# Masking attention scores on TensorE, with the softmax read straight from PSUM

**Profile.** One profiled execution on the slowest core, in us unless ns is written; L12 is line 12 of the kernel. 1 busy time (PEld: TensorE's weight loads), 2 busy tenths in 40 slices (PEclk: granted clock), 3 DMA queues, 4 the chain that ended last, 5 costly groups with the idle time before them and its releaser, 6 DMA issues.

```text
span 1075.7 us, 17989 instructions
## 1 busy us (share of the span) xinstructions
PE 1006.1 (94%) x5702; PEld 891.8 (83%) x5703; DVE 489.5 (46%) x782; ACT 402.6 (37%) x1026; POOL 257.1 (24%) x248
## 2 busy tenths in 40 slices
PE   7889998745999999999998699999999999999998
PEld 6778887634888888888886599999999999999997
DVE  3656669889162462662701463333333333333323
ACT  4545554313555555555544222212212212222111
POOL 1111111628363664666521200000000000000000
PEclk9955555777999999999999699999999999999999
DMA  8454343607342552652610310100000000000000
GB/s 209 103 131 114 97 108 110 204 5 266 125 156 84 189 178 95 198 204 76 195 59 30 98 49 13 38 11 21 29 10 20 29 10 20 29 0 0 30 1 30
DMA packets 95268, 90.73 MB, mean 84 GB/s; under 512 B 66240, under 2 KB 66240, under 8 KB 95232
## 3 DMA queue, kind: packets, MB, share of 16 engines
q1 hardware_dynamic: 84736, 67.68, 20.5%
q0 software_dynamic: 6896, 16.02, 5.0%
q10 hardware_dynamic: 3600, 6.57, 1.6%
HBM read 74.23 MB, written 16.00 MB: 84 GB/s over the span
## 4 chain that ended last, share of the span: by engine, by line
PE 86%; DVE 4%; issue 2%; ACT 2%; POOL 2%; SPq 2%; DMA 1%; ACTq 0%; POOLq 0%; DVEq 0%
PE ps L1580 28%; PE ps L1598 14%; PE ps L1493 13%; PE ps L1477 12%; PE ps L1353 4%; PE ps L1331 3%; PE ps L1510 3%; PE ps L1341 3%; PE ps L1309 2%; PE ps L1458 1%; SPq L379 1%; ACT probs L695 1%; PE ps L1553 1%; PE ps L1405 1%; POOL x_in L575 1%
## 5 line engine op out<-in xcount | busy, mean ns | idle before, releaser
L1580 PE MATMUL ps<-n_t,arena 128*128 (+1 forms) x1728 | 314.9, 337 | 0.9 <-ACT n_t L899 0.9
L1580 PEld LDWEIGHTS ps<-n_t,arena 128*128 128x128 f32 x1728 | 305.2, 189 | 7.4 <-ACT n_t L899 1.0
L1598 PE MATMUL ps<-arena,u_split 128*128 128x512 f32 x648 | 164.9, 399 | 0.9 <-DVE u_split L1242 0.9
L1056 DVE CAST arena<-stage 128x2048 fp32r<-128x2048 f32 x39 | 61.9, 1587 | 191.5 <-PE ps L1493 187.6
L1477 PE MATMUL ps<-arena,x_t 128*128 x600 | 145.8, 399 | 0.8 <-issue 0.8
L1493 PE MATMUL ps<-arena,h_t 128*128 x600 | 144.1, 396 | 1.8 <-ACT h_t L792 1.8
L1598 PEld LDWEIGHTS ps<-arena,u_split 128*128 128x128 f32 x648 | 118.7, 188 | 24.1 <-ACT u_split L883 1.3
L1235 DVE TENSOR_TENSOR act_u<-act_u,ps 128x384 f32<-128x384 f32 x72 | 40.0, 555 | 209.7 <-ACT act_u L872 209.3
L1477 PEld LDWEIGHTS ps<-arena,x_t 128*128 128x128 f32 x600 | 112.9, 192 | 24.0 <-issue 1.0
L1493 PEld LDWEIGHTS ps<-arena,h_t 128*128 128x128 f32 x600 | 112.0, 190 | 24.4 <-issue 1.9
L595 POOL TENSOR_TENSOR h_split<-h_raw,h_split 128x512 fp32r<-128x512 f32 x50 | 83.7, 1674 | 139.1 <-ACT h_split L782 138.0
(11 more groups left out here) (160 smaller groups left out, 1082.3 us busy)
## 6 DMA issues: line engine op xcount, KB each, us to landing
stage<-in_moe_w_dram SPq DMA_DIRECT2D x32, 1024.0 KB, 5.1
y_slots<-y_out ACTq DMA_DIRECT2D x25, 256.5 KB, 2.8
qk_in<-in_q_dram SPq DMA_DIRECT2D x48, 96.0 KB, 2.4
qk_in<-in_k_dram SPq DMA_DIRECT2D x48, 96.0 KB, 2.5
x_g<-x_rows SPq DMA_DIRECT2D x18, 256.0 KB, 2.9
out_dram<-o_buf SPq DMA_DIRECT2D x18, 256.0 KB, 2.1
v_in<-in_v_dram SPq DMA_DIRECT2D x24, 128.0 KB
stage<-in_moe_w_gate_dram SPq DMA_DIRECT2D x3, 1024.0 KB, 5.0
```

The costliest lines, as they stand in the source:

```text
L1056: dve.tensor_copy(high, stage[:, place, :]).then_inc(high_ready, 1)
L1580: last = mm_(ps[:, 2 * n + j % 2, 0:MT], arena[:, col:col + P], rows, start=cc == 0 and i == 0, stop=cc == KD - 1 and i == 2)
L1598: last = mm_(ps[:, 4 + t, :], u_split[:, j % 2, pa, t * P:(t + 1) * P], arena[:, at + pb * CH:at + pb * CH + 512], start=j == 0 and i == 0 ...
```

**Old kernel.**

| what | value |
|---|---|
| time, median of 3 runs | 1076.09 us |
| span of the profiled execution | 1075.7 us |
| TensorE busy | 1006.1 us (94%) |
| VectorE / ScalarE / GpSimd busy | 489.5 / 402.6 / 257.1 us |
| share of TensorE in the chain that ended last | 86% |
| granted TensorE clock in the 50 us from 100 us on | 0.50 |
| granted TensorE clock in the 50 us from 300 us on | 1.00 |

**Computes.**

```python
scores = scale * np.matmul(q, k.transpose(0, 1, 3, 2))
rel = pos[:, None] - pos[None, :]
mask_local = (rel >= 0) & (rel < 32)
mask_strided = (rel >= 0) & (pos[None, :] % 32 == pos[:, None] % 32)
scores = np.where(masks[None, :, :, :], scores, -1000000000.0)
attn = np.exp(scores - np.max(scores, axis=-1, keepdims=True))
attn = attn / (np.sum(attn, axis=-1, keepdims=True) + 1e-09)
x = np.matmul(attn, v)          # then _moe_ref(x), then _moe2_ref(x)
```

**Change tried.** The masks become bf16, and TensorE adds them into the scores' PSUM banks as the product of a bf16 identity and the mask, ahead of the score products, which accumulate on it. VectorE takes the row maximum from PSUM and scales it; ScalarE's exponentials read PSUM with the scale as a factor and keep no sums. The values get a 65th column of ones, so that the row sums come out of the value product, and VectorE inverts them from there. Scores are computed two units ahead instead of one, queries and keys are transposed eight ahead instead of seven, values have six buffers instead of four, and TensorE runs twelve products of ones before its first work.

```diff
-NEG = -1e9
+NEG = -1e9 / SCALE
+VB = 6
+LEAD = 8
+WARM = 12
+DV = DH + 1
...
-        v_in = a("v_in", [P, 4, HL * DH])
+        v_in = a("v_in", [P, VB, HL, DV])
...
-        FIRST_TILES = [[0, 1], [2, 3], [4, 5], [6, 7, 8]]
+        FIRST_TILES = [[0, 1], [2, 3], [4, 5, 6], [7, 8, 9]]
...
@@ sync @@
-                    sp.wait_ge(attn_ready, n - 3)
+                    sp.wait_ge(attn_ready, n - VB + 1)
...
-                    load_v(b_of(3), (j + 3) % UNITS, n0 + 3, wait=not (isinstance(n0, int) and n0 == 0))
+                    load_v(b_of(VB - 1), (j + VB - 1) % UNITS, n0 + VB - 1, wait=not (isinstance(n0, int) and n0 == 0))
...
@@ scalar, exps @@
                 if not first:
                     act.wait_ge(probsT_ready, n - 1)
-                    act.wait_ge(rinv_ready, n - 1)
                 for ch in range(HL):
-                    head = ch % 2 * 2 + ch // 2
-                    last = act.activation(probs[0:nq, r, ch, 0:nk], masked[0:nq, r, ch, 0:nk], ACT.Exp,
-                                          bias=neg_max[0:nq, r, ch:ch + 1],
-                                          accum_out=sums[0:nq, r, head:head + 1])
+                    at = ch % 2 * 2 * P
+                    last = act.activation(probs[0:nq, j % 2, ch, 0:nk],
+                                          ps[0:nq, 2 + 2 * (j % 2) + ch // 2, at:at + nk], ACT.Exp,
+                                          bias=neg_max[0:nq, j % 2, ch:ch + 1], scale=SCALE)
...
@@ vector @@
-                dve.scalar_tensor_tensor(masked[0:nq, r, :, 0:nk], src, SCALE,
-                                         mask[0:nq, 0:nk].unsqueeze(1).to_broadcast([nq, HL, nk]),
-                                         ALU.mult, ALU.add).then_inc(scores_masked, 1)
-                dve.wait_ge(scores_masked, n + 1)
-                dve.tensor_reduce(neg_max[0:nq, r, :], masked[0:nq, r, :, 0:nk], AX.X, ALU.max,
-                                  negate=True).then_inc(max_ready, 1)
+                dve.tensor_reduce(raw_max[0:nq, r, :], src, AX.X, ALU.max, negate=True).then_inc(raw_max_ready, 1)
+                dve.wait_ge(raw_max_ready, n + 1)
+                dve.tensor_scalar(neg_max[0:nq, r, :], raw_max[0:nq, r, :], SCALE, None, ALU.mult)\
+                   .then_inc(max_ready, 1)
...
             def normalise(j, n):
                 dve.wait_ge(attn_ready, n + 1)
+                heads = ps[0:nq, 7, 0:HL * DV].rearrange("p (h d) -> p h d", h=HL)
+                dve.tensor_scalar(sums[0:nq, r, :].unsqueeze(2), heads[:, :, DH:DV], 1e-9, None,
+                                  ALU.add).then_inc(sum_ready, 1)
+                dve.wait_ge(sum_ready, n + 1)
+                dve.reciprocal(rinv[0:nq, r, :], sums[0:nq, r, :]).then_inc(rinv_ready, 1)
                 dve.wait_ge(rinv_ready, n + 1)
...
             def attn_step(n, j, more=True):
                 if more:
-                    mask_max((j + 1) % UNITS, n + 1, first=isinstance(n, int) and n == 0)
-                inverse(j, n)
+                    row_max((j + 2) % UNITS, n + 2)
                 copy_probsT(j, n)
...
@@ tensor, scores @@
-                if not first:
-                    pe.wait_ge(scores_masked, n - 1)
+                if not (isinstance(n, int) and n < 2):
+                    pe.wait_ge(probs_ready, n - 1)
+                for half in range(2):
+                    both = ps[0:nq, 2 + 2 * (j % 2) + half, :].rearrange("p (c n) -> p c n", c=2)[:, :, 0:nk]
+                    mm_(both, ident_b[0:nq, 0:nq], mask[0:nq, 0:nk].unsqueeze(1).to_broadcast([nq, 2, nk]),
+                        start=True, stop=False)
...
                     last = mm_(ps[0:nq, 2 + 2 * (j % 2) + half, pair * 2 * P:pair * 2 * P + nk], qs, ks,
-                               start=True, stop=True)
+                               start=False, stop=pair == 1)
...
@@ tensor, weigh_values @@
-                    last = mm_(ps[0:nq, 7, head * DH:(head + 1) * DH], probs_t[0:nk, j % 2, ch, 0:nq],
-                               v_in[0:nk, j % 4, head * DH:(head + 1) * DH], start=True, stop=True)
+                    last = mm_(ps[0:nq, 7, head * DV:(head + 1) * DV], probs_t[0:nk, j % 2, ch, 0:nq],
+                               v_in[0:nk, j % VB, head, :], start=True, stop=True)
...
@@ tensor, attn_step @@
                 if more:
-                    scores((j + 1) % UNITS, n + 1, first=isinstance(n, int) and n == 0)
+                    scores((j + 2) % UNITS, n + 2)
                 transpose_probs(j, n)
...
+            pe.wait_ge(cst_dve, 1)
+            for _ in range(WARM):
+                mm_(ps[:, 7, :].rearrange("p (c n) -> p c n", c=4), ones[:, :],
+                    ones[:, :].unsqueeze(1).to_broadcast([P, 4, P]), start=True, stop=True)
             pe.wait_ge(cst, 1)
```

More of the change, by code:

```diff
@@ L104, in build @@
         ident_r = c("ident_r", [P, P], FP32R)
-        mask_first = c("mask_first", [P, P])
-        mask_local = c("mask_local", [P, P])
-        mask_stride = c("mask_stride", [P, P])
+        ident_b = c("ident_b", [P, P], BF16)
+        mask_first = c("mask_first", [P, P], BF16)
+        mask_local = c("mask_local", [P, P], BF16)
+        mask_stride = c("mask_stride", [P, P], BF16)
         gates = c("gates", [P, KD, 2 * E])
@@ L120, in build @@
         ids_now = c("ids_now", [P, 2, 1], U32)
+        raw_max = c("raw_max", [P, 2, HL])
         neg_max = c("neg_max", [P, 2, HL])
@@ L146, in build @@
         xg_split = a("xg_split", [P, MTT, 2, D], FP32R)
-        w = Region(WORK, END)
-        masked = w("masked", [P, 2, HL, P])
+        w = Region(WORK + 3 * HL * P * 4, END)
         probs = w("probs", [P, 2, HL, P])
@@ L229, in build @@
         qk_loaded = [sem(f"qk_loaded{i}") for i in range(QKB)]
-        v_loaded = [sem(f"v_loaded{i}") for i in range(4)]
+        v_loaded = [sem(f"v_loaded{i}") for i in range(VB)]
+        v_ones = sem("v_ones")
         qkT_ready = sem("qkT_ready")
@@ L233, in build @@
         scores_ready = sem("scores_ready")
-        scores_masked = sem("scores_masked")
+        ident_b_ready = sem("ident_b_ready")
+        raw_max_ready = sem("raw_max_ready")
         max_ready = sem("max_ready")
@@ L311, in v_target @@
             j = n % UNITS
-            count = sum(16 * (HL if i >= TILES else 1) for i in range(j % 4, j + 1, 4))
+            count = sum(16 * (HL if i >= TILES else 1) for i in range(j % VB, j + 1, VB))
             return count
-        V_BATCH = [sum(16 * (HL if i >= TILES else 1) for i in range(r, UNITS, 4)) for r in range(4)]
+        V_BATCH = [sum(16 * (HL if i >= TILES else 1) for i in range(r, UNITS, VB)) for r in range(VB)]
         def unit(j):
@@ L371, in load_v @@
                 if wait:
-                    sp.wait_ge(attn_ready, n - 3)
+                    sp.wait_ge(attn_ready, n - VB + 1)
                 if local:
-                    dst = v_in[:, j % 4, :].rearrange("p (h d) -> p h d", h=HL)
-                    sp.dma_start(dst, rows[0]).then_inc(v_loaded[j % 4], 16)
+                    sp.dma_start(v_in[:, j % VB, :, 0:DH], rows[0]).then_inc(v_loaded[j % VB], 16)
                 else:
                     for h in range(HL):
-                        sp.dma_start(v_in[0:nk, j % 4, h * DH:(h + 1) * DH], rows[h])\
-                          .then_inc(v_loaded[j % 4], 16)
+                        sp.dma_start(v_in[0:nk, j % VB, h, 0:DH], rows[h]).then_inc(v_loaded[j % VB], 16)
             def chunk(place, src, before=None):
@@ L401, in _ @@
                 load_qk(ONE(0), w, w, wait=False)
-                if w < 3:
+                if w < VB - 1:
                     load_v(ONE(0), w, w, wait=False)
@@ L439, in rows_stored @@
                     sp.wait_ge(x_stored[i], 16 * batches * UNITS // 2)
-            for j in range(1, UNITS - 3):
+            for j in range(1, UNITS - VB + 1):
                 loads(lambda o: ONE(B - 1), (B - 1) * UNITS + j, j, qk=False)
@@ L664, in _ @@
             act.wait_ge(cst, 1)
+            act.activation(ident_b[:, :], ident[:, :], ACT.Copy).then_inc(ident_b_ready, 1)
             act.activation(ident_r[:, :], ident[:, :], ACT.Copy).then_inc(cst_act, 1)
@@ L686, in exps @@
                 _, _, nq, nk, _ = unit(j)
-                r = j % 2
                 act.wait_ge(max_ready, n + 1)
@@ L703, in attn_step @@
                 if tile:
-                    copy_qkT((j + 7) % UNITS, n + 7, first=isinstance(n, int) and n + 7 < UNITS)
+                    copy_qkT((j + LEAD) % UNITS, n + LEAD, first=isinstance(n, int) and n + LEAD < UNITS)
             for w in FIRST_TILES[0] + FIRST_TILES[1]:
@@ L712, in _ @@
                     copy_qkT(w, w, first=True)
-            for j in range(2, 5):
+            for j in range(2, 4):
                 attn_step(j, j)
             with act.Fori(0, B - 1) as b:
-                for j in range(5, UNITS + 5):
+                for j in range(4, UNITS + 4):
                     n = b * UNITS + j
                     attn_step(n, j % UNITS)
```

(65 more changed lines are left out.)

**Estimate beforehand.** The prediction took TensorE at the half clock to bound attention, with sync-queue loads as second bound. About 12 us from the full clock and 3 us from first-batch warming were to come off, giving 1061 us, range 1045 to 1091.

**Effect.** Change in run time: +1.4%.

The changed kernel took 1091.25 us (median of 4 runs, 1090.25 to 1091.87), against 1075.82 us of the kernel before: ratio 1.0142, interval 1.0127 to 1.0157, a loss of 15.4 us. Almost all of it arose in the attention stage. VectorE began its last normalisation at 196.5 us before and at 211.4 us after, 14.9 us later; from there to the end both profiled executions needed the same (1075.7 - 196.5 = 879.2 us, 1090.2 - 211.4 = 878.8 us).

The account below looks back on a forecast made before the run.

Parts of the forecast that it names:

- TensorE is the bound of attention, at the half clock: Attention stage, first 200 us: TensorE alone fills the chain between scores of successive local units, 3.77 us apart, at half clock.
- What VectorE and ScalarE lose is not on the chain there: Attention: VectorE's masking pass, ScalarE's accumulator reads and most score-to-probability latency come off, none on the half-clock chain.
- Two mask products cost about 0.45 us a unit, up to 20 us over 45 units, less 5 for stalls: Attention, TensorE: two added mask products a unit, say 0.45 us; up to 20 us over 45 units, less perhaps 5.
- Denser work on TensorE, more value buffers and a longer lead bring the full clock in a good part of the stage, at 2.5 us a unit: Attention: rarer idle gaps bring the full clock, about 2.5 us a unit; about 12 us gained in all.
- The first batch gains 3 us from warming: First batch of attention: 3 us more gained, because TensorE is warmed there.
- The sync queue sets a floor of 4.73 us for a strided unit: Attention loads: 4.73 us a strided unit, 1.7 a local one; a batch takes 38 us at best against 45.
- The other side: clock at half, mask products bare, about 1091 us: Attention: the clock stays at half, mask products lie bare on the chain, about 1091 us; slower given 0.27.

**Why the prediction was wrong.**

The measured time is 1091.25 us; 1061 us was predicted, with a range up to 1091, and "faster" was held likeliest. The main cause is the mask products: two more matmuls for each unit (one unit is four heads of 90 to 108 queries, 48 units in all) in the queue of the engine that was already full, 0.39 us a unit. With masking put back on VectorE and everything else of the change kept, the kernel took 1078.55 us, 12.7 us less than the changed one. With the mask products alone added to the old kernel, it took 1091.11 us. The step that failed is that denser work on TensorE would bring the full clock in a good part of the stage; the clock stayed at half from 60 to 200 us in the changed kernel's trace.

- *TensorE is the bound of attention, at the half clock.* Right. Its groups alone filled the chain, 3.80 us a unit on average before and 4.19 us after.
- *What VectorE and ScalarE lose is not on the chain there.* Right. They got 18 and 26 us lighter in sum; with VectorE masking again the unit was 3.79 us, the same as before. And the old kernel with mask products, which keeps all of VectorE's and ScalarE's work, took as long as the changed one, 1091.11 against 1091.25 us.
- *Two mask products cost about 0.45 us a unit, up to 20 us over 45 units, less 5 for stalls.* Right in kind, a little too high. A local unit's pair took 0.43 us on the chain, and the mean was 0.39 us (4.19 - 3.80); making each twice added the same again, to 4.57 us. The score products, from which the price was taken, take 0.14 us for each 128 columns (1.11 us for eight), the mask products 0.11. From the 12th to the 40th unit, 0.39 us a unit come to 10.7 of the 14.9 us. The Trainium skill, "TensorE: Matmul & The Clock Gate", section "Back-to-back issue gap", gives N / 1.2 ns as the gap from one matmul of N columns to the next at the half clock. An estimate from that figure is 213 ns for 256 columns. The trace agrees, with 0.43 us for two.
- *Denser work on TensorE, more value buffers and a longer lead bring the full clock in a good part of the stage, at 2.5 us a unit.* This is the step that failed. TensorE was 99% busy from 100 to 150 us, and the granted clock was 0.50; it was 98% busy at 0.50 before. With twice the mask products it was 99% busy from 60 to 180 us, at 0.50. That busy share was in plain sight before, beside the clock it did not raise, and should have capped the chance of this step. Two of the four runs with twice the mask products were 8 to 11 us shorter than the traced one, with a mean granted clock of 0.896 and 0.902 against 0.887, so a rise in some runs is likely there; what brings it stays open. The size was about right where the clock did rise: in one run of the old kernel with mask products it went up at 92.9 us, units took 2.7 us on average and 2.1 to 3.3 us each until about 124 us, and the whole run took 1076.44 us against 1090.92 to 1094.08 us of its other runs.
- *The first batch gains 3 us from warming.* It did at first: the second unit was normalised at 20.33 us instead of 23.06. But then TensorE waited 7.52 us for queries and keys, which came late behind the 2 MB of expert weights issued at that time, and went on at the half clock. At the 12th unit it stood 5.75 us behind (66.98 against 61.23). I had not looked for what a faster start would run into. Issuing those weights behind the third batch took 4.0 us off (1078.55 to 1074.59 us, with VectorE masking in both). Nor was the warm start there each time: in two traces of kernels with the twelve products of ones the full clock was gone at 11.5 us, behind a wait of 1.1 to 1.2 us for probabilities, and the second unit was normalised only at 24.6 us. One of the two was the kernel with VectorE masking and the later weights, so it was 3.9 us ahead at the 12th unit without the head start. The other had the weights at their place and neither mask products nor any masking; it had no wait over 1.6 us for queries and keys in the first 60 us, and was at the 12th unit at 65.78 us; the kernel with VectorE masking, with head start and a wait of 7.6 us, was there at 66.11 us. So the head start brought nothing there while the loads came late.
- *The sync queue sets a floor of 4.73 us for a strided unit.* Right as a price: the loads of a strided unit are 4.7 us apart in the changed kernel too. From the second batch on they did not bind in its trace, as a batch of 12 units at 4.19 us takes 50 us, against 38.6 by the prediction's terms (6 x 4.73 + 6 x 1.7). They did where units had run ahead of them: with the weights loaded late, strided units of the first batch took 4.9 to 6.6 us, although the clock was at half there. In the old kernel with mask products they were on the chain for a part of the stretch at the full clock, and 12 units, nearly all of them in that stretch, took 36.2 us (88.43 to 124.63 us). That is a little less than 38.6, probably because some values lay loaded ahead.
- *The other side: clock at half, mask products bare, about 1091 us.* This is what happened. It was given 0.27. That the time came out so near 1091 us is in part luck: the mask products cost 12.7 us where up to 20 less 5 were put, and the first batch lost time where a gain had been expected.

The parts of the loss, as measured: 10.7 us from the 12th to the 40th unit; 5.75 us up to the 12th, a mixture of 12 units' mask products, the load wait, the warming and where each trace had the full clock (39.6 to 49.8 us before, 43.2 to about 53.5 us after), which no run here takes apart; and 1.6 us back over the last eight units, in which TensorE waited 6.0 us before and 3.4 us after. That the longer lead shortened these waits is likely, but was not tested by itself. The sum is 14.9 us. That scores two ahead and the column of ones cost or bring anything in the steady state is not seen: 3.79 us a unit with them, 3.80 without.

By medians of whole kernels the steps are 1076.49 us (the kernel before, run beside the two with VectorE masking), 1074.59 (the change with VectorE masking and the weights late), 1078.55 (the weights at their place) and 1091.25 (the mask products). Loading the weights later was not tried in the old kernel, so its 4.0 us are what can be gained in the changed one, and not a proven part of the loss.

**What to carry to other kernels.**

Before work moves to TensorE to relieve other engines, look at whose groups the chain is made of. If it is TensorE's alone, the move costs the full price of each matmul at the clock that this stage really has, and what the other engines lose is worth nothing. A gain that needs the clock to rise should be counted only if some row of the kernel at that busy share shows it risen. A faster start is worth something only if the loads are ahead of it. And where runs of one kernel differ by more than the effect that is looked for, the one profiled run can be the odd one: read its time beside those of the others.

**What the runs showed of the hardware.**

- **The recorded clock can be wrong ahead of its first fall.** In the old kernel with mask products the record says 1.00 for 40 to 60 us, while its units took 3.7 to 4.3 us there; the groups fell from 0.97 and 1.43 us to 0.58 and 0.89 us only at 92.9 us, with the record at 1.00 on both sides. Group durations tell the real clock. The Trainium skill, "TensorE: Matmul & The Clock Gate", section "Seeing it yourself", warns that recorded clock events have been seen to be unreliable. This trace is a case of it. The mean granted clock misleads in the same way: it is 0.941 for this run of 1076.44 us, and 0.973 to 0.980 for the slower runs of the same kernel. The trace's row for the time before the rise:

```profile
40.00:60.00 20.00, 20.00 (x135) 17.67 (x132) 11.11 (x30) 9.86 (x45) 3.02 (x5) 1.00 0.39 94
```

- **The clock can rise or not in runs of one kernel.** Kernels near the half-clock bound ranged from 1076.44 to 1094.08 us (five runs of one) and from 1076.14 to 1091.39 us (four of another), and the profiled run was the fastest in both. In both its trace shows a stretch at the full clock behind the 60th microsecond, which the changed kernel's trace lacks. What decides it is open. From 60 us on TensorE was busy for 31.07 of 32 us ahead of the rise at 92.9 us; from 60 to 180 us in the changed kernel it was busy for 118.20 of 120 us, and no rise came.
- **The full clock was lost behind waits, but not behind each.** In the changed kernel the four transposes took 0.55 us before the 7.52 us of waiting and 0.90 us behind it. A wait of 1.22 us at 10 us was followed by eight score products of 0.69 us (full clock) in one trace of a kernel with VectorE masking, and of 1.18 us (half clock) in another.
